# An attention round in another order on four engines: transposes first, long scores one and a half rounds ahead

## The edit

Only the order of calls changes; the instructions and their shapes stay. In the list of TensorE a round now begins with its transposes; both score steps follow, and they are steps 2rd+3 and 2rd+4 instead of 2rd+2 and 2rd+3, so that three steps instead of two are scored before the first round. The halves of the first weighting of a pair move one round earlier, and the second weighting and the turning of the coefficients move from the next pair's first round into the pair's own last round, the turning ahead of the weighting. Mixing is in a pair's rounds 0 and 1, and turning of the normed tile in rounds 2 and 3. ScalarE and VectorE get orders to match, and in the feed-forward of the last pair the mixing is after blocks 2 and 3 (3 and 4 before) and the turning after 6 and 8 (7 and 9 before).

```diff
--- before.py
+++ after.py
@@ -431,7 +431,13 @@
             n = g % BANKS
             return sc_ps[:, n // 2, n % 2, 0:TH] if n < 4 else (ms_ps, yb_ps)[n - 4][:, 0:TH]
 
-        V_BEFORE = 3, 5
+        V_BEFORE = 3, 4, 5
+        V_AFTER = 4, 5, 6
+        AHEAD = len(V_BEFORE)
+
+        def coming(rd):
+
+            return [n for n in (2 * rd + AHEAD, 2 * rd + AHEAD + 1) if n < STEPS]
 
         assert KT == 3
 
@@ -445,9 +451,7 @@
 
 
 
-        SCALED, TURNED = 1, 2
-        IN_ROUNDS = (3, 4), (6, 7)
-        IN_FFN = (3, 4), (7, 9)
+        IN_FFN = (2, 3), (6, 8)
 
         GATE_ROUND = 1
         GS = 11
@@ -939,28 +943,28 @@
                     proj_out(b, g)
                 for tt in range(NC):
                     v_evac(b, tt)
-                    if tt + 1 in V_BEFORE:
-                        exps(b, V_BEFORE.index(tt + 1))
+                    if tt + 1 in V_AFTER:
+                        exps(b, V_AFTER.index(tt + 1))
                 for rd in range(ROUNDS):
-                    m, i = divmod(2 * rd, PSTEPS)
-                    if m:
-                        if i == TURNED:
-                            yt_out(b, m - 1)
-                        after_pair(b, m - 1, i, IN_ROUNDS)
+                    m, r = divmod(rd, E)
+                    if m and r == 0:
+                        yt_out(b, m - 1)
                     p_out(b, rd)
-                    if rd + 1 < ROUNDS:
-                        exps(b, 2 * rd + 2)
-                        exps(b, 2 * rd + 3)
+                    if m and r >= 2:
+                        nt_out(b, 2 * (m - 1) + r - 2)
+                    for n in coming(rd)[0:1]:
+                        exps(b, n)
+                    if r == E - 1:
+                        coefs_out(b, m)
+                    for n in coming(rd)[1:2]:
+                        exps(b, n)
                     if rd == GATE_ROUND:
                         act.wait_ge(gate_step, b * GS + 7)
                         nc.scalar.activation(g_exp[:, :, :].rearrange("p t e -> p (t e)"),
                                              g_exp[:, :, :].rearrange("p t e -> p (t e)"),
                                              ACT.Exp).then_inc(gate_exp, 1)
-                    if m and i == 0:
-                        coefs_out(b, m - 1)
-                    if m:
-                        after_pair(b, m - 1, i + 1, IN_ROUNDS)
-                coefs_out(b, NPAIR - 1)
+                    if m and r < 2:
+                        x2_out(b, 2 * (m - 1) + r)
                 yt_out(b, NPAIR - 1)
                 for n in range(NPAIR * FT):
                     act.wait_ge(f1_full, b * NPAIR * FT + n + 1)
@@ -1267,30 +1271,34 @@
             def walk(b, more):
                 for g in range(NPROJ):
                     proj_out(b, g)
-                maxima(b, 0)
-                maxima(b, 1)
+                for n in range(AHEAD):
+                    maxima(b, n)
                 for rd in range(ROUNDS):
-                    m, i = divmod(2 * rd, PSTEPS)
-                    more_rounds = rd + 1 < ROUNDS
-                    if more_rounds:
-                        maxima(b, 2 * rd + 2)
-                    if m:
-                        if i == TURNED:
-                            yt_out(b, m - 1)
-                        after_pair(b, m - 1, i, IN_ROUNDS)
+                    m, r = divmod(rd, E)
+                    slot = 2 * (m - 1) + r
+                    if r == E - 1:
+                        coefs(b, m)
+                    if m and r == 0:
+                        scaled(b, m - 1)
                     p_out(b, rd)
-                    if more_rounds:
-                        maxima(b, 2 * rd + 3)
+                    if m and r == 0:
+                        yt_out(b, m - 1)
+                    if m and r == 3:
+                        nt_out(b, slot - 2)
+                    for n in coming(rd)[0:1]:
+                        maxima(b, n)
+                    if m and r == 2:
+                        nt_out(b, slot - 2)
+                    if m and r in (1, 2):
+                        moments(b, slot - 1)
+                    for n in coming(rd)[1:2]:
+                        maxima(b, n)
                     if rd == GATE_ROUND:
                         gate_logits(b)
                     if rd == GATE_ROUND + 1:
                         gates(b)
-                    if i + 2 == PSTEPS:
-                        coefs(b, m)
-                    if m:
-                        if i + 1 == SCALED:
-                            scaled(b, m - 1)
-                        after_pair(b, m - 1, i + 1, IN_ROUNDS)
+                    if m and r in (1, 2):
+                        normed(b, slot - 1)
                 scaled(b, NPAIR - 1)
                 yt_out(b, NPAIR - 1)
                 for m in range(NPAIR):
@@ -1612,23 +1620,19 @@
                 for par in range(2):
                     pe.wait_ge(y_stored[par], 16 * (NU // 2))
                 for rd in range(ROUNDS):
-                    m, i = divmod(2 * rd, PSTEPS)
-                    if rd + 1 < ROUNDS:
-                        scores(b, 2 * rd + 2)
-                    if m:
-                        after_pair(b, m - 1, i, IN_ROUNDS)
+                    m, r = divmod(rd, E)
                     turned(b, rd)
-                    if rd + 1 < ROUNDS:
-                        scores(b, 2 * rd + 3)
-                    if i == 0 and m:
-                        coefs_turned(b, m - 1)
-                        weighted(b, m - 1, 1, range(NB))
-                    if i >= 4:
-                        weighted(b, m, 0, HALVES[i // 2 - 2])
-                    if m:
-                        after_pair(b, m - 1, i + 1, IN_ROUNDS)
-                weighted(b, NPAIR - 1, 1, range(NB))
-                coefs_turned(b, NPAIR - 1)
+                    if m and r >= 2:
+                        n_turned(b, 2 * (m - 1) + r - 2)
+                    for n in coming(rd):
+                        scores(b, n)
+                    if m and r < 2:
+                        mixed(b, 2 * (m - 1) + r)
+                    if r in (1, 2):
+                        weighted(b, m, 0, HALVES[r - 1])
+                    if r == E - 1:
+                        coefs_turned(b, m)
+                        weighted(b, m, 1, range(NB))
                 pe.wait_ge(nt_lo, b * NC + NC - 2)
                 for m in range(NPAIR):
                     if m == NPAIR - 1:
```

## The computation

```python
# 1. linear recurrence over time, 8 heads of 48 (cut)
y[:, :, t] = einsum('bhd,bhde->bhe', rt, state + u*kt (x) vt);  state = wt*state + kt (x) vt
# 2. a top-2 mixture of 4 attention experts, head size 64
logits = x @ w_gate;  w = softmax over the two largest of 4
for e in range(4):
    q, k, v = x @ wq[e], x @ wk[e], x @ wv[e]
    scores = where(causal, -1e9, (q @ k.T) / 8)
    a = exp(scores - scores.max(-1)); a /= a.sum(-1) + 1e-9
    out += (gate of e, zero outside the top 2) * (a @ v @ wo[e])
# 3. layer norm and feed-forward
xn = (x - mean(x)) / sqrt(var(x) + 1e-6) * g_ln
out = x + relu(xn @ w_ch1) @ w_ch2        # 384 -> 1536 -> 384
```

## Where the time went without the edit

| | us |
|---|---|
| time, median of 3 runs (lowest, highest) | 805.49 (804.73, 807.14) |
| time of the profiled execution | 807.38 |
| its span in the trace | 805.9 |
| TensorE matmul busy (share of the span) | 737.5 (92%) |
| TensorE weight load busy | 680.8 (84%) |
| VectorE busy | 441.7 (55%) |
| ScalarE busy | 367.7 (46%) |
| GpSimd busy | 148.9 (18%) |
| mean granted TensorE clock | 0.968 |

### Its profile

One profiled execution on the slowest core, in us unless ns is written; L12 is line 12 of the kernel. 1 busy time (PEld: TensorE's weight loads), 2 busy tenths in 40 slices (PEclk: granted clock), 3 DMA queues, 4 the chain that ended last, 5 costly groups with the idle time before them and its releaser, 6 DMA issues.

```text
span 805.9 us, 18708 instructions
## 1 busy us (share of the span) xinstructions
PE 737.5 (92%) x6922; PEld 680.8 (84%) x6922; DVE 441.7 (55%) x1056; ACT 367.7 (46%) x838; POOL 148.9 (18%) x159
## 2 busy tenths in 40 slices
PE   4788988787889999999899999989999999999998
PEld 3667777675788799999779999887899999779998
DVE  5888787787567642226665222566532236764221
ACT  4667767776356522115664112356522225663210
POOL 3566566664101100000011000001100000110000
PEclk9889888999799999999999999999999999999999
DMA  6665856674100010000001000000100000000000
GB/s 167 172 141 117 225 116 183 148 143 105 58 1 1 18 43 21 21 17 7 1 1 60 20 11 11 23 1 2 59 11 12 20 20 1 2 2 1 20 20 21
DMA packets 102204, 40.77 MB, mean 51 GB/s; under 512 B 86000, under 2 KB 101488, under 8 KB 102128
## 3 DMA queue, kind: packets, MB, share of 16 engines
q1 hardware_dynamic: 101856, 38.55, 18.8%
q0 software_dynamic: 272, 1.18, 0.5%
HBM read 30.19 MB, written 9.54 MB: 49 GB/s over the span
## 4 chain that ended last, share of the span: by engine, by line
PE 70%; DVE 10%; issue 8%; ACT 7%; POOL 2%; SPq 1%; DVEq 1%; DMA 1%; ACTq 0%; POOLq 0%
PE sc_ps L1460 19%; PE tp L1581 19%; PE sc_ps L1596 5%; PE tp L1489 4%; PE tp L1460 3%; PE mx_ps L1460 3%; PE mx_ps L1503 3%; DVE grow L1010 2%; DVE suf L992 2%; PE y_ps L1418 2%; PE mx_ps L1596 2%; PE sc_ps L1472 1%; DVE nmax L1126 1%; PE y_ps L1412 1%; ACT pr L879 1%
## 5 line engine op out<-in xcount | busy, mean ns | idle before, releaser
L967 ACT ACTIVATE hT_hi<-sc_ps 128x256 fp32r<-128x256 f32 x144 | 54.8, 384 | 192.5 <-PE sc_ps L1460 192.5
L1460 PE MATMUL sc_ps<-aT_hi,w_hi 128*128 128x256 f32 x432 | 123.1, 285 | 0.0
L1460 PE MATMUL sc_ps<-aT_hi,w_lo 128*128 128x256 f32 x432 | 122.2, 283 | 0.0
L1460 PE MATMUL sc_ps<-aT_lo,w_hi 128*128 128x256 f32 x432 | 122.2, 283 | 0.0
L1302 DVE SCALAR_TENSOR_TENSOR hT_lo<-sc_ps,hT_hi 128x256 fp32r<-128x256 f32 x144 | 60.7, 424 | 72.0 <-ACT hT_hi L967 71.4
L1581 PE MATMUL tp<-w_hi,hT_hi 128*128 128x384 f32 x288 | 97.3, 338 | 0.0
L1581 PE MATMUL tp<-w_hi,hT_lo 128*128 128x384 f32 x288 | 96.8, 336 | 0.0
L1581 PE MATMUL tp<-w_lo,hT_hi 128*128 128x384 f32 x288 | 96.8, 336 | 0.0
L758 POOL TENSOR_TENSOR spread<-coef,gate 128x256 f32<-128x256 f32 x24 | 14.2, 612 | 374.4 <-DVE coef L1143 374.4
L1460 PEld LDWEIGHTS sc_ps<-aT_lo,w_hi 128*128 128x128 f32 x432 | 82.3, 190 | 0.0
L1460 PEld LDWEIGHTS sc_ps<-aT_hi,w_lo 128*128 128x128 f32 x432 | 82.2, 190 | 0.0
(11 more groups left out here) (185 smaller groups left out, 1712.8 us busy)
## 6 DMA issues: line engine op xcount, KB each, us to landing
nat_w<-in_w SPq DMA_DIRECT2D x16, 288.0 KB, 3.3
nat_k<-in_k SPq DMA_DIRECT2D x16, 288.0 KB, 3.9
nat_r<-in_r SPq DMA_DIRECT2D x16, 288.0 KB, 3.8
vc<-in_v SPq DMA_DIRECT2D x32, 144.0 KB, 2.8
stage<-in_moe_w_ch SPq DMA_DIRECT2D x6, 768.0 KB, 5.7
x_scratch<-ystage SPq DMA_DIRECT2D x16, 288.0 KB, 3.6
out<-ost SPq DMA_DIRECT2D x24, 192.0 KB, 1.9
xs<-x_scratch SPq DMA_DIRECT2D x3, 1152.0 KB, 5.8
```

The costliest lines, as they stand in the source:

```text
L967: nc.scalar.activation(hT_hi[:, n % FT, :], sc_ps[:, n % 4 // 2, n % 2, 0:TF], ACT.Relu).then_inc(h_hi, 1)
L1460: last = pe.matmul(o, a, c, start=(i == 0), stop=(i == len(ops) - 1), skip_group_check=True)
```

## Expected

The prediction took the span as bound by TensorE, its work unchanged, with only idle time in the attention rounds to win. It summed 805.5 - 6.2 + 1.2 = 800.5 us, range 792 to 809.

## On the chip

Run time went up by 2.5%.

The changed kernel takes 826.81 us (median of 4 runs, 824.92 to 828.85) beside 806.32 us for the kernel before in the same runs. The ratio is 1.0249, 95% interval 1.0225 to 1.0273: it is slower by 2.5%, some 20 us. The profiled execution of it has a span of 823.4 us, 17.5 us more than before.

What follows compares the result with a forecast made beforehand.

Steps and rivals of the forecast that it cites:

- The span is bound by TensorE, what can be won is its idle time in the rounds, 16 us at most.: Attention rounds: TensorE is busy 33.01 of 37 us, so 4.0 us a sequence, about 16 us over four, is the ceiling.
- The first pair's rounds are a loop over the long exponential; the new order takes it out, 0.39 us a round, 6.2 us in all.: First pair's rounds: 3.06 us falls to 2.67 us, with VectorE replacing the long exponential; 6.2 us over four rounds, four sequences.
- In the other pairs small gains and losses, 0.3 us a sequence.: Other two pairs: small gains from earlier long scores, small losses elsewhere; a loss of 0.3 us a sequence, 1.2 us in all.
- the crowded list of VectorE: A pair's third round: VectorE's copy, maximum, split, moments, maximum, norm bring small losses, within the 0.3 us a sequence.
- the coefficients turned with no scores left to fill the wait: Coefficients turned ahead of the last weighting, no scores filling the wait: a small loss, within the 0.3 us a sequence.
- The strongest way to the other side: TensorE stands behind the normed tile, 10.4 us, 809.7 us.: Rounds 2 and 3: VectorE late, 1.3 us for each of two pairs, 10.4 us; slower by over 0.3% had 0.28.

## Looking back

### Why the prediction was wrong

The forecast was 800.5 us, 792 to 809, with 55% for faster. The kernel takes 826.8 us against 806.3 us. The main cause of the loss is the new place of one call: in the last round of each pair, TensorE's list now has the turning of the softmax and gate coefficients ahead of the pair's last weighting, and TensorE stands in front of it for 0.70, 0.37 and 1.26 us in the three pairs of a sequence, with 1.75 us of weighting behind it. With that one call moved between the halves of the weighting the kernel took 814.8 us, which gives back 12.0 of the 20.5 us; about 3 us of these are the clock, see below. What the call waits for is two things at once: the chain over exponentials, coefficients on VectorE and multiplication on GpSimd, and the bank that it shares with the normed tile. In the first pair the chain alone ends the wait, in the other two both end within 0.2 us of each other. With GpSimd's part of the chain done twice the kernel took 845.1 us, 18.2 us more for 12 x 1.3 us of work. With the norm early TensorE still stood for 1.42 us in the last round of the third sequence, for the bank, which came 1.0 us after GpSimd's result.

In the kernel before, the call (L1515) came behind the weighting, and TensorE did not wait for it. The last round of the third sequence there, TensorE, then VectorE, then GpSimd (start, us, engine, line, operation):

```profile
575.77 1.75 PE L1503 MATMUL mx_ps<-pT_upper,v_sb 128*64 128x128 f32 x28
577.45 0.66 PE L1515 MATMUL mx_ps<-ident,spread 128*128 128x128 f32 x4
...
575.44 0.16 DVE L1140 TENSOR_SCALAR coef<-rowsum 128x8 f32<-128x8 f32 x1
575.63 0.20 DVE L1143 RECIPROCAL coef<-coef 128x8 f32<-128x8 f32 x1
...
576.00 1.18 POOL L758 TENSOR_TENSOR spread<-coef,gate 128x256 f32<-128x256 f32 x2 [1.49 <-DVE coef L1143]
```

The second cause is VectorE reaching the layer norm of a pair's second tile too late: moved earlier, alone, it gave back 6.2 us (820.6 us), and both moves together 16.8 us (810.0 us).

Point by point:

- "The span is bound by TensorE, what can be won is its idle time in the rounds, 16 us at most." Right as an account. It is a bound on the gain only: nothing bounds the idle time from above. It rose from 4.10 to 6.30 us in the third sequence's rounds.
- "The first pair's rounds are a loop over the long exponential; the new order takes it out, 0.39 us a round, 6.2 us in all." Right in direction, and right for the one interval that it describes: 2.50 us against 3.04 us. Mis-sized as a term, since rounds 1 to 3 were taken to be like round 0. Rounds 1 and 2 carry the gates on VectorE, over which the new loop runs: the rounds 0 to 2 won 0.59 us together, 2.2 us in four sequences. With the new order of scores alone round 1 took 2.64 us, as the sum says, and round 2, behind the gates, 3.42 us; the three together came to the same 8.57 us. The fourth of these rounds is a pair's last one: it has the weighting and the coefficients now and went from 3.18 to 4.94 us. A loop that leads over another engine takes over all that this engine has in its list.
- "In the other pairs small gains and losses, 0.3 us a sequence." This is the step that failed. It measured 0.41 + 1.68 + 1.43 = 3.5 us in a sequence without a fall of the clock. Both places were named, the crowded list of VectorE and the coefficients turned with no scores left to fill the wait, but neither was worked out. The trace of the kernel before has what it takes (the lines above): coefficients 0.16 + 0.20 us and two multiplications in 1.18 us are 1.5 us without hand-overs, against 0.95 us of transposes and, in the last round, 0.5 us of turning and no score step at all. In the kernel after, GpSimd was through 3.3 us behind the last round's first transpose, since the late norm stands ahead of the coefficients on VectorE; with the norm early it was 1.6 us. The 1.75 us of weighting that stood ahead of the same call covered it, and this cover is what the change took away.
- "The strongest way to the other side: TensorE stands behind the normed tile, 10.4 us, 809.7 us." Right in kind: in the trace after it waits 1.11 us there in the eighth round of the third sequence and 0.69 us in the twelfth, 7.0 us in all four. It is the smaller of the two causes, and the larger stands in series with it, as the sum of the two gains shows.
- The clock was in no sentence. In the second wait of the last round it fell to half in two of four sequences, at about 1.5 us each. With matmuls of no use put into these waits, the fall was gone from the profiled execution and the kernel took 822.7 us, not more. The Trainium skill, "TensorE: Matmul & The Clock Gate", section "HAM oscillation — how this bites in real kernels", says of a loop of matmuls with a wait for a DMA in each turn that TensorE is throttled in the wait and starts the next turn cold. The trace agrees as to what follows, with 0.50 granted from within the second of two waits, of 0.69 and 1.26 us, on. It differs in the wait: the section's is 3 to 5 us for a DMA in one piece, these are short ones for VectorE, GpSimd and ScalarE with work between them, and only two of four sequences fell.
- That both halves of the change lose alone was not foreseen either. The new order of scores alone took 818.5 us, because the long score that stood between two mixings was gone and the second one waited for ScalarE's copy (12.3 us of waits in all). The new places of the pair's work with the old scores took 856.0 us.

Is the new order bad, then? Not as a whole. With the coefficients between the halves, the moments earlier and one copy on ScalarE ahead of an exponential, it takes 804.1 us, 0.44% less than the kernel before; a sequence's rounds then take 43.04 us instead of 44.35 us. Open is what that order of scores is worth without the other moves, and whether the bank shared by the normed tile and the coefficients could be had apart. Of the 2.9 us lost outside the rounds, 1.8 us lie at the values, where the third score step brought a wait of 2.0 us for ScalarE's copy of the last ones; with the step behind them that wait was gone and round 0 grew by 3.0 us in all (811.9 us against 812.3 us). The other 1.1 us lie ahead of the first rounds, within the scatter of the traces.

### What to carry to other kernels

Before a call is moved forward in the list of an in-order engine, add up every chain that feeds it, other engines, their lists and the emptying of its bank included, and compare it with the work that stands ahead of the call in its new place; on the engine that bounds the kernel, ready work belongs in front of a call that waits. A bank or tile that several such calls share turns one late copy into a wait for all of them. When an engine in a chain is shared, count what else its list holds in exactly that round: the rounds with gates, norms or coefficients are not like the first one.

### What the runs showed of the hardware

TensorE's clock can fall in the middle of a busy stage. In 4.00 us with two waits TensorE was busy for 1.91 us, and the grant went to half in the second of them, at 433.2 us; but only in two of four sequences, with the same instructions and much the same waits. With work without use in the waits it stayed up in the one execution profiled: 24 bf16 matmuls of 128 columns, 0.61 us for the first 8. The window of the fall in the kernel after:

```profile
429.00:433.00 4.00, 1.91 (x18) 1.22 (x14) 2.79 (x10) 1.76 (x4) 1.34 (x3) 1.00 0.00 0
433.00:437.00 4.00, 3.41 (x30) 3.11 (x32) 0.45 (x1) 0.60 (x1) 0.39 (x1) 0.57 0.02 4
```

With the filler, the same two windows have TensorE busy for 3.02 and 3.63 us and a clock of 1.00:

```profile
429.00:433.00 4.00, 3.02 (x42) 2.62 (x39) 2.78 (x10) 1.76 (x4) 1.26 (x3) 1.00 0.02 4
433.00:437.00 4.00, 3.63 (x47) 3.15 (x45) 1.22 (x2) 0.79 (x2) 0.47 (x1) 1.00 0.00 0
```
